# Gated linear attention in chunks: inverses of 32-token blocks, 32x32 tiles, and beta moved into the mask

## The chip, the cores and the metric

One Trainium2 chip, one NeuronCore. The kernel is one program on five engines that run their own instruction queues and meet at semaphores: TensorE (PE, with its weight loads shown as PEld), VectorE (DVE), ScalarE (ACT), GpSimd (POOL) and SyncE (SP), whose queue issues nearly all copies of this program. The metric is device microseconds of the whole program; lower is better.

## The reference, cut to what matters

The program computes attention with a delta rule, then a mixture of experts with one expert per token, then a soft mixture of experts. Only the attention is touched by the change. There are 4 batches x 8 heads = 32 independent sequences of 768 tokens, 48 features each:

```
k_n = k / (norm(k) + 1e-6)
for t in range(S):
    y[t] = q[t] @ state
    v_old = k_n[t] @ state
    state = state + beta[t] * outer(k_n[t], v[t] - v_old)
```

The loop over tokens is replaced by chunks of 64 tokens. Within a chunk the updates depend on each other through a triangular system: with L the strictly lower triangle of beta-weighted key products, the right-hand sides z = v - k_n @ state have to be multiplied by the inverse of (1 + L). All data are float32.

## The kernel before

Attention is one function with one queue per engine. Twelve pairs of chunk steps (m = 0 to 11, CHUNKS = 12, C = 64) cover 768 tokens; index s = 2m + x is one step of 64 tokens, x choosing batches 0 and 1 or batches 2 and 3, so a step handles two batches (the two halves of the 128 partitions, `half(f)`) by eight heads. A slot n of the main loop, which runs on TensorE, ScalarE and VectorE alike, works on three steps at once: `stages(n)` gives a = n (transposes of keys and queries, then the scores), b = n - 5 (the inverse of the chunk's triangle is put together) and c = n - 6 (the state is applied and updated). There are 24 + 6 = 30 slots.

The way of the inverse is long. In stage a, VectorE writes the masked scores of keys and queries to the tile LP. SyncE copies the key part to DRAM (`rows_out`, tensor lt_rows) and gathers the 16x16 diagonal blocks of both steps of a pair into the tile blk (`diagonal_in`). GpSimd inverts the 128 blocks of 16x16 by substitution, some 30 short instructions (`block_inverse`). SyncE copies the inverses to DRAM (tensor inverse_rows) and loads them back in another layout (`inverse_in`, tile TC), VectorE spreads them into block-diagonal form (`spread`, tile T16), and in stage b TensorE doubles the block size from 16 to 32 to 64 (`levels`), with VectorE's `level` (tile EB) and ScalarE's copies (W, TTF) in between. GpSimd also adds the unit diagonal to LP (`add_identity`) and makes the normalised keys k_sb and their product with beta, kb_sb (`keys`).

The order on the two queues that matter here is written out by hand. GpSimd runs, for each m: `keys(m + 1)`, two `add_identity`, `block_inverse(m)`. SyncE runs:

```
for m in range(CHUNKS):
    rows_out(2 * m)
    if m > 0:
        inverse_in(m - 1)
    if m + 2 < CHUNKS:
        sp.wait_ge(ev_tr, 6 * m + 6)
        keys_in(m + 2)
    rows_out(2 * m + 1)
    diagonal_in(m)
    if m > 0:
        values_in(m)
inverse_in(CHUNKS - 1)
```

`keys_in` loads four pieces of keys and four of queries, `values_in` four of values, one per batch, each for eight heads and 64 tokens. On TensorE the first thing in slot n is the transpose of the keys of step n, which waits for kn_rdy, the semaphore of `keys(n // 2)`. A 64x64 matmul uses one quadrant of the array, given by the half of the partitions it reads and the half it writes. Where the loop runs over heads and halves with the same half on both sides (`levels`, and the products with TTF and with LP), two of the four quadrants are in use; the products with the state use all four.

Of the kernel before, what the change touches and what calls it, by code (L numbers as in the profile page):

```python
# [21 lines left out]
P = 128  # L22
# [23 lines left out]
def attention(nc, q, k, v, beta, x_rows, ident):  # L46
# [7 lines left out]

    with ExitStack() as ctx:
# [6 lines left out]
        C = 64  # L62
# [3 lines left out]
        RING, KB_RING = 8, 10  # L66
        BLOCK_STEP = 16 * C + 16
        NB = C // 16

# [4 lines left out]
        tinv_dram = nc.dram_tensor("inverse_rows", [2, P, 16, 32], F32, kind="Internal").ap()  # L74

        k_sb = sb("k_sb", [P, 2, 2, H, DP])
        q_sb = sb("q_sb", [P, 2, 2, H, DP])
        kb_sb = sb("kb_sb", [P, KB_RING, H, DP])
        v_sb = sb("v_sb", [P, 2, 2, H, D])
        KQ = sb("KQ", [P, RING, 2, NPAIR, P])  # L80
        KBT = sb("KBT", [P, 2, NPAIR, P])
        LP = sb("LP", [P, RING, 2, H, C])
        T16 = sb("T16", [P, 2, H, 2, C])
        EB = sb("EB", [P, H, C])
        W = sb("W", [P, 2, H, C])
        TTF = sb("TTF", [P, 2, H, C])
        ZB = sb("ZB", [P, H, D])
        UB = sb("UB", [P, H, D])
        ST = sb("ST", [P, 2, 2, NPAIR, D])
        TC = sb("TC", [P, 2, H, 2, 16])  # L90
        bet_row = sb("bet_row", [16, CHUNKS, 2, C])
        bet = sb("bet", [P, CHUNKS, 2 * H])
# [8 lines left out]
        eye = sb("eye", [P, C])  # L101
        lvl = sb("lvl", [P, 2, C])
        bmask = sb("bmask", [P, NB, 16])

        s_const, s_mz, zeroed = sem("s_const"), sem("s_mz"), sem("zeroed")
        s_beta, s_bt, bet_rdy = sem("s_beta"), sem("s_bt"), sem("bet_rdy")
        k_in, q_in, v_in = ([sem(f"{n}_in{i}") for i in range(2)] for n in "kqv")
        squared, sumsq, root, inv_norm, small = sem("squared"), sem("sumsq"), sem("root"), sem("inv_norm"), sem("small")
        kn_rdy, kb_rdy = sem("kn_rdy"), sem("kb_rdy")
        pe_tr, pe_sc, pe_e, pe_t = sem("pe_tr"), sem("pe_sc"), sem("pe_e"), sem("pe_t")  # L110
        pe_z, pe_u, pe_s, pe_y = sem("pe_z"), sem("pe_u"), sem("pe_s"), sem("pe_y")
        pe_yi = sem("pe_yi")
        ev_tr, ev_sc, ev_e, ev_t = sem("ev_tr"), sem("ev_sc"), sem("ev_e"), sem("ev_t")
        ev_z, ev_u, ev_s, ev_y = sem("ev_z"), sem("ev_u"), sem("ev_s"), sem("ev_y")
        lt_out = [sem(f"lt_out{i}") for i in range(4)]
        lt_rdy, diag_in, inv_step, inverted = sem("lt_rdy"), sem("diag_in"), sem("inv_step"), sem("inverted")
        inv_out, inv_in, ev_16 = sem("inv_out"), [sem(f"inv_in{i}") for i in range(2)], sem("ev_16")
# [14 lines left out]

        @block.tensor
        def _(pe):
            pe.wait_ge(s_const, 1)
            pe.wait_ge(s_beta, 64)
# [3 lines left out]
            pe.wait_ge(bet_rdy, 1)  # L140
            pe.wait_ge(zeroed, 4)

            def turn(bank, rows):
                for p in range(NPAIR):
                    mm = pe.transpose(TS[:, bank, p * P:(p + 1) * P], rows[:, 2 * p:2 * p + 2].rearrange("p h d -> p (h d)"), ident[:, :])  # L145
                mm.then_inc(pe_tr, 1)

            def levels(bank, stationary, moving, done):
                for h in range(H):
                    for f in range(2):  # L150
                        mm = pe.matmul(ET[half(f), bank, h * C:(h + 1) * C], stationary[half(f), h], moving[half(f), h], start=True, stop=True)  # L151
                mm.then_inc(done, 1)

            for n in range(SLOTS):
                a, b, c = stages(n)
                if a is not None:
                    pe.wait_ge(kn_rdy, a // 2 + 1)
                    at_least(pe, ev_sc, a)
                    turn(0, k_sb[:, a // 2 % 2, a % 2])
                if c is not None:  # L160
                    at_least(pe, ev_s, c)
                    for p in range(NPAIR):
                        for g in range(2):
                            for f in range(2):
                                mm = pe.matmul(ZS[half(f), g, p * D:(p + 1) * D], KQ[half(g), c % RING, 0, p, half(f)],  # L165
                                               ST[half(g), c % 2, f, p], start=True, stop=True)
                    mm.then_inc(pe_z, 1)
# [1077 lines left out]
```

## Time and profile before

| | us |
|---|---|
| median of 3 runs | 874.43 (872.31 to 875.65) |
| the profiled execution, its own time | 877.65 |
| its span, first to last instruction | 875.8 |
| busy in the span: PE, PEld | 691.0, 619.4 |
| busy in the span: DVE, ACT, POOL | 226.3, 185.8, 251.7 |
| mean granted clock of TensorE (1.0 is 2.4 GHz) | 0.898 |

The profile is one execution. Busy time counts an engine's instructions, not its waits. Copies issued by SyncE are shown on SPq: the duration there is the time for which the issue held the queue, and the landing is given apart. A matmul in float32 leaves two records. Each view is of the same execution, and times in it count from the start of the span.

### The profile page before, as it was taken

To read this page: it belongs to the slowest core of one execution; us is meant where nothing else is said; L and a number is where in the kernel's file an instruction comes from. 1 tells how busy PE (TensorE), PEld (TensorE's weight loads), DVE (VectorE), ACT (ScalarE), POOL (GpSimd) and SP (SyncE) were. 2 spreads that over 40 slices of the span, in tenths; PEclk is the share of its full clock that TensorE was granted. 3 is DMA by queue.
4 is the path that set the end of the run, shared out by engine and by line. 5 is a ranking of instruction groups with operands and counts; after the bars stand their busy time and mean duration, and the time that the engine had idled before them with its cause. 6 is when DMAs were issued, how large, how long until landed. Compare 5 with 4: busy or idle time off the path is not lost. (4 is left out here: it accounts for less than half of the span.)

```text
span 875.8 us, 24801 instructions
## 1 busy us (share of the span) xinstructions
PE 691.0 (79%) x11082; PEld 619.4 (71%) x11083; DVE 226.3 (26%) x402; ACT 185.8 (21%) x364; POOL 251.7 (29%) x544
## 2 busy tenths in 40 slices
PE   2534977996798689987920489999999999998864
PEld 2424976885797678887410489999999999995422
DVE  2322433532444252532240210110011001105203
ACT  2212322332333233222351200000000000003102
POOL 3366346535644656411027000000000000002640
PEclk9957888997889898997965699999999999999978
DMA  5433543454254333311914640340312404304886
GB/s 94 73 64 66 98 79 72 75 103 82 53 100 83 75 67 71 68 28 60 375 46 156 233 145 4 140 144 0 144 72 72 144 0 144 137 7 145 317 297 217
DMA packets 189372, 95.19 MB, mean 109 GB/s; under 512 B 157536, under 2 KB 180448, under 8 KB 189280
## 3 DMA queue, kind: packets, MB, share of 16 engines
q1 hardware_dynamic: 186976, 88.68, 36.5%
q0 software_dynamic: 2304, 5.13, 1.6%
q8 instruction: 77, 1.26, 0.6%
q14 instruction: 15, 0.12, 0.0%
HBM read 74.50 MB, written 19.28 MB: 107 GB/s over the span
## 5 line engine op out<-in xcount | busy, mean ns | idle before, releaser
L807 PE MATMUL ebank<-xsT,wb 128*128 x768 | 144.9, 349 | 3.9 <-issue 3.8
L807 PEld LDWEIGHTS ebank<-xsT,wb 128*128 128x128 f32 x768 | 141.5, 191 | 5.3 <-issue 5.1
L815 PE MATMUL ebank<-hT,wb 128*128 128x216 f32 x768 | 142.8, 346 | 0.0
L815 PEld LDWEIGHTS ebank<-hT,wb 128*128 128x128 f32 x768 | 140.3, 190 | 0.0
L853 DVE TENSOR_SCALAR hT<-ebank 128x432 f32<-128x432 f32 x48 | 29.2, 608 | 249.0 <-PE ebank L807 249.0
L1160 POOL MEMSET own<- 128x8 f32 x1 | 0.1, 105 | 311.0 <-POOLq L730 311.0
L145 PE MATMUL apair<-ident,k_sb 128*128 128x128 f32 x96 | 21.3, 362 | 72.3 <-POOL k_sb L362 62.7
L145 PEld LDWEIGHTS apair<-ident,k_sb 128*128 128x128 f32 x96 | 13.6, 179 | 76.0 <-POOL k_sb L362 64.0
L393 POOL TENSOR_TENSOR LP<-LP,eye 128x512 f32<-128x512 f32 x24 | 31.4, 1306 | 99.6 <-DMA lt_rows<-LP 99.6
L387 POOL TENSOR_TENSOR inv<-inv,tmp 128x15 f32<-128x15 f32 (+4 forms) x180 | 54.4, 302 | 14.1
L830 ACT COPY yT<-ebank 128x432 f32 x16 | 8.3, 520 | 233.4 <-PE ebank L815 233.4
L386 POOL TENSOR_TENSOR tmp<-blk,inv 128x15 f32<-128x15 f32 (+4 forms) x180 | 53.1, 295 | 14.1
L243 ACT COPY KQ<-apair 128x512 f32<-128x512 f32 x48 | 28.0, 583 | 90.6 <-PE apair L145 88.7
L794 PE MATMUL ebank<-ident,x_rows 128*128 128x128 f32 x72 | 9.9, 302 | 46.1 <-DMA x_rows<-sorted_rows 46.1
L315 DVE TENSOR_TENSOR EB<-apair,lvl 128x512 f32<-128x512 f32 x48 | 33.2, 692 | 40.1 <-PE apair L151 40.1
L794 PEld LDWEIGHTS ebank<-ident,x_rows 128*128 128x128 f32 x72 | 9.2, 158 | 47.0 <-DMA x_rows<-sorted_rows 47.0
L343 DVE TENSOR_TENSOR LP<-apair,mask 128x1024 f32<-128x1024 f32 x24 | 29.4, 1225 | 44.0 <-PE apair L215 29.4
L151 PE MATMUL apair<-T,LP 64*64 64x64 f32 x768 | 35.9, 260 | 2.3 <-issue 0.9
L151 PEld LDWEIGHTS apair<-T,LP 64*64 64x64 f32 x768 | 32.2, 170 | 7.5 <-issue 5.3
L215 PE MATMUL apair<-KQ,KBT 64*64 64x128 f32 x768 | 32.7, 298 | 5.4 <-ACT KQ L243 3.4
L719 POOL DMA_INDIRECT sorted_rows<-x_rows,pos x24 | 23.3, 969 | 46.4 <-ACT x_rows L627 40.6
L326 DVE TENSOR_TENSOR ZB<-v_sb,apair 128x384 f32<-128x384 f32 x24 | 13.3, 553 | 76.5 <-PE apair L165 76.5
(220 smaller groups left out, 1043.9 us busy)
## 6 DMA issues: line engine op xcount, KB each, us to landing
wb<-in_moe_w SPq DMA_DIRECT2D x26, 1536.0 KB, 10.2
lt_rows<-LP SPq DMA_DIRECT2D x48, 128.0 KB, 3.1
x_rows<-in_moe_w SPq DMA_DIRECT2D x4, 1536.0 KB, 12.8
x_rows<-sorted_rows SPq DMA_DIRECT2D x4, 1155.0 KB, 9.7
k_sb<-in_k SPq DMA_DIRECT2D x48, 96.0 KB, 3.2
q_sb<-in_q SPq DMA_DIRECT2D x48, 96.0 KB, 3.1
v_sb<-in_v SPq DMA_DIRECT2D x48, 96.0 KB, 3.0
out<-yT SPq DMA_DIRECT2D x12, 384.0 KB, 4.6
```

The source lines that it names most:

```text
L145: mm = pe.transpose(TS[:, bank, p * P:(p + 1) * P], rows[:, 2 * p:2 * p + 2].rearrange("p h d -> p (h d)"), ident[:, :])
L151: mm = pe.matmul(ET[half(f), bank, h * C:(h + 1) * C], stationary[half(f), h], moving[half(f), h], start=True, stop=True)
L215: mm = pe.matmul(TS[half(f), g, p * P:(p + 1) * P].rearrange("p (w t) -> p w t", w=2), KBT[half(g), a % 2, p, half(f)], KQ[half(g), a % RI ...
L243: act.copy(dst.rearrange("p q n -> p (q n)"), TS[:, n % 3 % 2]).then_inc(ev_tr, 1)
L315: dve.tensor_tensor(EB[:, :, :], ET[:, lv].rearrange("p (h n) -> p h n", h=H), bc(lvl[:, lv].unsqueeze(1), [P, H, C]), ALU.mult).then_inc( ...
L343: dve.tensor_tensor(LP[:, a % RING].rearrange("p w h t -> p h w t"), TS[:, :, :].rearrange("p g (q w t) -> p (g q) w t", q=NPAIR, w=2), bc ...
L386: step(pool.tensor_tensor(x, bc(u[:, j, j + 1:16].unsqueeze(2), [P, *w]), bc(t[:, j, 0:j + 1].unsqueeze(1), [P, *w]), ALU.mult))
L387: step(pool.tensor_tensor(t[:, j + 1:16, 0:j + 1], t[:, j + 1:16, 0:j + 1], x, ALU.subtract))
L393: pool.tensor_tensor(lt, lt, bc(eye[:, :].unsqueeze(1), [P, H, C]), ALU.add).then_inc(lt_rdy, 1)
L807: mm = pe.matmul(bank[b][:, at:at + WIN], wb1[:, half, i, f * P:(f + 1) * P], xsT[:, i, bass.ds(col, WIN)], start=(i == 0), stop=(i == KT ...
L815: mm = pe.matmul(bank[HB + d // PER][:, d % PER * WIN:(d % PER + 1) * WIN], wb2[:, half, f, d * P:(d + 1) * P], hT[:, f, :], start=(f == 0 ...
L853: dve.tensor_scalar(hT[:, at:to].rearrange("p f n -> p (f n)"), bank[b][:, 0:(to - at) * WIN], 0.0, None, ALU.max).then_inc(ev_h[b], 1)
```

## The change

The inverse is no longer doubled to 64. Blocks of 32 tokens are put together from two 16-token inverses, and a chunk of 64 is solved in two steps: the first 32 tokens (u1), their effect taken off the right-hand side of the second 32 (r2, ZB2), then these (u2). Matmuls of this part use 32x32 tiles (`quarter`). Odd heads (g = 1) lie in the other half of the partitions than even heads of the same batch (`f ^ g`), so that loads of keys, queries and beta go by batch and by parity of the head. Beta is multiplied into the mask by ScalarE (MB) and into UB by VectorE; the tile kb_sb, its transposes, the unit diagonal on LP and the spreading disappear. The inverses are written to DRAM in a 32-wide layout with zeros beside them and come back as T16 and its transpose TT16, which TensorE reads directly. The core of the diff:

```diff
 # SyncE
-            def load(dst, src, m, arrived):
-                for b in range(B):
-                    sp.dma_start(dst[half(b % 2), b // 2], src[b, :, m * C:(m + 1) * C, :].rearrange("h p d -> p h d")).then_inc(arrived, 16)
+            def load_swapped(dst, src, m, arrived):
+                for x in range(2):
+                    for f in range(2):
+                        for g in range(2):
+                            sp.dma_start(dst[half(f ^ g), x, g::2, 0:D], src[2 * x + f, g::2, m * C:(m + 1) * C, :].rearrange("h p d -> p h d")).then_inc(arrived, 16)
 
             def keys_in(m):
                 if m < CHUNKS:
-                    for src, dst, arrived in ((k, k_sb, k_in), (q, q_sb, q_in)):
-                        load(dst[:, m % 2, :, :, 0:D], src, m, arrived[m % 2])
+                    at_least(sp, pe_s, 2 * (m - K_RING) + 2)
+                    load_swapped(k_sb[:, m % K_RING], k, m, k_in[m % 2])
+                    at_least(sp, ev_tr, 4 * (m - 2) + 4)
+                    load_swapped(q_sb[:, m % 2], q, m, q_in[m % 2])
...
             def inverse_in(m):
                 sp.wait_ge(inverted, m + 1)
-                sp.dma_start(tinv_dram[m % 2], inv[:, :, :, :].rearrange("p r k c -> p r (k c)")).then_inc(inv_out, 16)
-                sp.wait_ge(inv_out, 16 * m + 16)
+                for j in range(2):
+                    sp.dma_start(tinv_dram[m % 2, j::2, :, :, 16 * j:16 * j + 16].rearrange("p r k c -> p (r k) c"),
+                                 inv[j::2, :, :, :].rearrange("p r k c -> p (r k) c")).then_inc(inv_out, 16)
+                sp.wait_ge(inv_out, 32 * m + 32)
                 for x in range(2):
-                    at_least(sp, ev_16, 2 * (m - 1) + x + 1 if m > 0 else 0)
-                    sp.dma_start(TC[:, x].rearrange("p h k c -> p h (k c)"),
-                                 tinv_dram[m % 2, 64 * x:64 * x + 64].rearrange("(h g) r x -> (g r) h x", g=2 * NB)).then_inc(inv_in[x], 16)
+                    at_least(sp, ev_w, 2 * (m - 1) + x + 1)
+                    whole = tinv_dram[m % 2, C * x:C * x + C].rearrange("(h g) i k c -> k (g i) h c", g=2 * NB)
+                    sp.dma_start(T16[:, x], whole[0]).then_inc(t_in[x], 16)
+                    sp.dma_start(TT16[:, x, 0:NPAIR], whole[1, :, 0:NPAIR]).then_inc(t_in[x], 16)
+                    for f in range(2):
+                        sp.dma_start(TT16[half(f), x, NPAIR:H], whole[1, half(1 - f), NPAIR:H]).then_inc(t_in[x], 16)
...
+            for i in range(2):
+                for j in range(2):
+                    sp.dma_start(flat[P * i:P * i + P, 512 * j:512 * j + 512], zero).then_inc(zero_out, 16)
+            values_in(0)
             for m in range(CHUNKS):
                 rows_out(2 * m)
-                if m > 0:
+                if m == 0:
+                    sp.wait_ge(zero_out, 64)
+                else:
                     inverse_in(m - 1)
-                if m + 2 < CHUNKS:
-                    sp.wait_ge(ev_tr, 6 * m + 6)
-                    keys_in(m + 2)
+                keys_in(m + 2)
                 rows_out(2 * m + 1)
                 diagonal_in(m)
-                if m > 0:
-                    values_in(m)
+                values_in(m + 1)
             inverse_in(CHUNKS - 1)
 # GpSimd
-                pool.tensor_tensor(kb_sb[:, first:first + 2].rearrange("p s h d -> p (s h) d")[:, :, 0:D], ks,
-                                   bc(bet[:, m].unsqueeze(2), [P, 2 * H, D]), ALU.mult).then_inc(kb_rdy, 1)
...
             for m in range(CHUNKS):
                 if m + 1 < CHUNKS:
                     keys(m + 1)
-                add_identity(2 * m)
-                add_identity(2 * m + 1)
                 block_inverse(m)
 # ScalarE
+            def mask_beta(s):
+                at_least(act, ev_sc, s - 1)
+                for h in range(H):
+                    ins = act.activation(MB[:, s % 2, h, 0, :], mask[:, :], ACT.Copy, scale=bet[:, s // 2, s % 2, h:h + 1])
+                ins.then_inc(mb_rdy, 1)
```

TensorE's slot in the new kernel, in its order and without the index arithmetic (the number is that of matmuls; transposes are of 128x128):

```
c: wait ev_s, ev_y;  state_products with keys, then with queries     32 of 64x64, 48 columns -> pe_yi
a: wait ev_tr;       scores                                         16 of 64x64, 128 columns -> pe_sc
c: wait ev_z, ev_w;  u1 = W * ZB, first 32 tokens                   16 of 32x32, 48 columns -> pe_u1
b: wait t_in, ev_w;  LP * T16                                       32 of 32x32, 32 columns -> pe_e
c: wait ev_u1;       r2 = LP * U1                                   16 of 32x32, 48 columns -> pe_r2
b: wait ev_e;        EB * TT16                                      32 of 32x32, 32 columns -> pe_t
c: wait ev_z2;       u2 = W * ZB2, second 32 tokens                 16 of 32x32, 48 columns -> pe_u2
a: turn(a + 1): wait kn_rdy, q_in, ev_sc;  8 transposes             -> pe_tr
c: wait ev_ub;       LP * UB onto the output                        16 of 64x64, 48 columns -> pe_y
c:                   keys * UB, the state's update                  16 of 64x64, 48 columns -> pe_s
```

VectorE's slot is now: ZB, (sums), LP with MB, EB, ZB2, W = TT16 + the product, UB with beta, (the norm's six small steps), the state. ScalarE's is: (square), U1, (root), mask_beta(a + 1), the copies of the two transposes of a + 1, the output rows.

## Rows read from the trace of the kernel before

**Rows 1.** Busy time by stretch: length, busy us and count by engine, clock, DMA, GB/s

```profile
55.60:327.80 272.20, 214.92 (x6072) 196.31 (x6072) 104.68 (x165) 83.33 (x155) 143.28 (x325) 0.86 0.43 81
376.40:409.00 32.60, 27.50 (x997) 26.30 (x991) 9.61 (x14) 8.14 (x15) 0.00 (x0) 0.96 0.09 20
```

**Rows 2.** SyncE timeline, one turn: start, us, what was issued

```profile
207.16 0.34 SPq L478 DMA_DIRECT2D inverse_rows<-inv  x1
209.18 0.99 SPq L482 DMA_DIRECT2D TC<-inverse_rows  x2
210.22 3.26 SPq L446 DMA_DIRECT2D k_sb<-in_k  x4
...
216.23 1.31 SPq L467 DMA_DIRECT2D lt_rows<-LP  x2
220.64 0.36 SPq L474 DMA_DIRECT2D blk<-lt_rows  x1
...
237.72 0.34 SPq L478 DMA_DIRECT2D inverse_rows<-inv  x1
```

**Rows 3.** GpSimd timeline, the same turn: an inverse's first instruction, the keys behind it

```profile
224.94 0.61 POOL L382 TENSOR_TENSOR inv<-i 128x256 f32<-128x256 f32 x1 [3.03 <-DMA blk<-lt_rows]
...
237.65 1.47 POOL L362 TENSOR_TENSOR k_sb<-k_sb,nrm 128x768 f32<-128x768 f32 x1
```

**Rows 4.** DVE timeline: LP of the step whose rows go out at 216.23

```profile
199.67 1.23 DVE L343 TENSOR_TENSOR LP<-apair,mask 128x1024 f32<-128x1024 f32 x1 [1.00 <-PE apair L215]
```

**Rows 5.** SyncE timeline: the first, tenth and twelfth issue of the inverses

```profile
55.60 0.34 SPq L478 DMA_DIRECT2D inverse_rows<-inv  x1
...
327.77 0.34 SPq L478 DMA_DIRECT2D inverse_rows<-inv  x1
...
376.36 0.34 SPq L478 DMA_DIRECT2D inverse_rows<-inv  x1
```

**Rows 6.** Waits between 55.6 and 376.4: total us, times, longest

```profile
PE apair L145 <- POOL k_sb L362: 60.6, 10, 11.3
```

**Rows 7.** Issues on SyncE by line: ns min/median/max, first and last start

```profile
L446 SPq DMA_DIRECT2D k_sb<-in_k x48: 611/635/1235, 2.0 to 303.9; - x48
...
L461 SPq DMA_DIRECT2D bet_row<-in_beta x4: 661/682/838, 7.6 to 9.9; - x4
...
L482 SPq DMA_DIRECT2D TC<-inverse_rows x24: 360/368/1932, 57.6 to 379.6; - x24
```

**Rows 8.** Part 6 of the page, DMA issues: count, KB each, median us to landing

```profile
k_sb<-in_k SPq DMA_DIRECT2D x48, 96.0 KB, 3.2
...
inverse_rows<-inv SPq DMA_DIRECT2D x12, 256.0 KB, 2.0
...
blk<-lt_rows SPq DMA_DIRECT2D x12, 128.0 KB, 3.4
```

**Rows 9.** PE timeline behind the wait for keys, and later in the turn

```profile
208.61 1.12 PE L145 MATMUL apair<-ident,k_sb 128*128 128x128 f32 x4 [7.14 <-POOL k_sb L362]
209.66 1.11 PE L165 MATMUL apair<-ST,KQ 64*64 64x48 f32 x32
...
215.31 0.66 PE L145 MATMUL apair<-ident,q_sb 128*128 128x128 f32 x4
...
223.35 0.68 PE L165 MATMUL apair<-ST,KQ 64*64 64x48 f32 x32
...
224.55 1.15 PE L151 MATMUL apair<-T,LP 64*64 64x64 f32 x32
...
230.92 1.05 PE L215 MATMUL apair<-KQ,KBT 64*64 64x128 f32 x30
```

**Rows 10.** Groups by line, DVE: busy us, mean ns, idle before

```profile
L326 DVE TENSOR_TENSOR ZB<-v_sb,apair 128x384 f32<-128x384 f32 x24 | 13.3, 553 | 76.5 <-PE apair L165 76.5
```

**Rows 11.** SyncE timeline, start of the program

```profile
16.04 2.67 SPq L446 DMA_DIRECT2D v_sb<-in_v  x4
...
37.18 1.31 SPq L467 DMA_DIRECT2D lt_rows<-LP  x2
```

More of the change, by code:

```diff
@@ L139, in _ @@
             mm.then_inc(s_bt, 1)
-            pe.wait_ge(bet_rdy, 1)
[L141 to L152, printed above, removed]
+            pe.wait_ge(zeroed, 4)
@@ new lines, in state_products @@
+            def state_products(c, w, at, first):
+                for p in range(NPAIR):
+                    for g in range(2):
+                        for f in range(2):
+                            mm = pe.matmul(ZS[half(f), g, at + p * D:at + (p + 1) * D], KQ[half(g), c % RING, w, p, half(f ^ g)],
+                                           ST[half(g), c % 2, f, p], start=first or p == 0, stop=first, skip_group_check=True)
+                return mm
+            turn(0)
+            pe.wait_ge(bet_rdy, 1)
@@ L164, in _ @@
                             for f in range(2):
-                                mm = pe.matmul(ZS[half(f), g, p * D:(p + 1) * D], KQ[half(g), c % RING, 0, p, half(f)],
-                                               ST[half(g), c % 2, f, p], start=True, stop=True)
-                    mm.then_inc(pe_z, 1)
-                if a is not None:
-                    pe.wait_ge(kb_rdy, a // 2 + 1)
-                    turn(1, kb_sb[:, a % KB_RING])
-                if b is not None:
-                    pe.wait_ge(lt_rdy, b + 1)
-                    pe.wait_ge(ev_16, b + 1)
-                    at_least(pe, ev_t, 3 * b)
-                    levels(0, LP[:, b % RING, 0], T16[:, b % 2, :, 0], pe_e)
@@ L185, in _ @@
[L185 to L192 removed]
+                                mm = pe.matmul(UY[quarter(f ^ g, 0), g, p * D:(p + 1) * D], W[quarter(f, 0), c % 2, g * NPAIR + p],
+                                               ZB[quarter(f, 0), 0, g * NPAIR + p], start=True, stop=True)
@@ new lines, in _ @@
+                    mm.then_inc(pe_u1, 1)
+                if b is not None:
+                    pe.wait_ge(t_in[b % 2], 64 * (b // 2 + 1))
+                    at_least(pe, ev_w, b)
+                    for p in range(NPAIR):
+                        for g in range(2):
+                            h = g * NPAIR + p
+                            for r in range(2):
+                                for j in range(2):
+                                    mm = pe.matmul(ET[quarter(r ^ g, j), g, p * C2:(p + 1) * C2], LP[quarter(r, j), b % RING, 0, h, C2 * j:C2 * j + C2],
+                                                   T16[quarter(r, j), b % 2, h], start=True, stop=True)
+                    mm.then_inc(pe_e, 1)
@@ new lines, in _ @@
+                if b is not None:
+                    dve.wait_ge(pe_t, b + 1)
+                    dve.tensor_tensor(heads(W[:, b % 2]), heads(TT16[:, b % 2]), pairs(ET[:, :, P:2 * P]), ALU.add).then_inc(ev_w, 1)
+                if c is not None:
+                    dve.wait_ge(pe_u2, c + 1)
+                    dve.tensor_tensor(heads(UB[:, :, :]), pairs(UY[:, :, 0:ZC]),
+                                      bc(bet[:, c // 2, c % 2].rearrange("p (g q) -> p g q", g=2).unsqueeze(3), [P, 2, NPAIR, D]), ALU.mult).then_inc(ev_ub, 1)
@@ L337, in _ @@
                     state = ST[:, c % 2].rearrange("p f q d -> p f (q d)")
[L338 to L347 removed]
+                    dve.tensor_tensor(state, state, UY[:, :, ZC:2 * ZC], ALU.add).then_inc(ev_s, 1)
         @block.gpsimd
```

320 lines of the change are left out of this document (154 added, 166 removed).

## The prediction

> **What bounds the kernel now.** I read the stretches first. The changed function, attention, is over at about 409 us of an 875.8 us span; the rest, some 467 us, is code that the change does not touch [rows 1]. Inside attention no engine is full: in the steady stretch TensorE is busy 214.9 of 272.2 us at a mean granted clock of 0.86, DVE 105, ACT 83, POOL 143 [rows 1]. So something else sets the pace, and the next view is the SyncE queue, which issues the copies in program order.
>
> One turn of its loop takes 207.16 to 237.72, 30.6 us, and is a closed ring [rows 2]. The block inverses of pair m-1 are done and their copy to DRAM is issued (207.16); that lands and the reloads TC are issued 2.02 us later (209.18); they take 1.04 us to issue; then eight loads of keys and queries hold the queue for 6.01 us (210.22 to 216.23); only then does rows_out(2m+1) go out; 4.41 us later it has landed and the gather of the diagonal blocks is issued (220.64); after 4.30 us GpSimd starts the next inverses (224.94, [rows 3]), which take 12.78 us. The sum is 2.02 + 1.04 + 6.01 + 4.41 + 4.30 + 12.78 = 30.56. What rows_out carries had been written by DVE at 199.67 + 1.23 = 200.90 [rows 4], 15.3 us before the queue reached it: the queue is late, not the engines.
>
> Two more views agree. From the first issue of the inverses (55.60) to the tenth (327.77) nine turns take 272.17 us, 30.24 each; the last two turns, in which no keys remain to load, take (376.36 - 327.77) / 2 = 24.3 [rows 5]. The 5.9 us between them is the 6.01 us of issuing, so an issue on this queue is paid in full. And TensorE waits 60.6 us in ten waits for normalised keys [rows 6], which GpSimd makes right behind an inverse (237.65, [rows 3]).
>
> **The change, term by term.** I follow the same ring. The SyncE loop keeps its order; what it issues grows.
>
> *Keys and queries.* Heads are split into even and odd, so each of the eight loads becomes two of half the bytes: sixteen issues per turn. Do halves issue in half the time? The present ones take a median 0.635 us for 96 KB, a beta row copy 0.682 us for 24 KB, and a 128 KB TC reload 0.368 us [rows 7]. Bytes do not order these; all the 64-partition loads sit at 0.6 or more. I take 0.635 for each half: 8 x 0.635 = +5.1 us per turn. Bounds: 0 (if issue goes with bytes) and +6.0 (the 0.75 per issue that this turn really took).
>
> On this the Trainium skill points the other way: "DMA: Bandwidth & Descriptors", section "Issuing engines are not separate DMA queues", calls the time to initiate a DMA usually small beside the DMA itself. By that sentence the further issues would be nearly free; here eight issues hold the ring 6.01 us, about twice the 3.2 us in which one lands [rows 2, 8], so the trace does not agree.
>
> *The inverses' way out and back.* Out: one copy of 2 KB rows becomes two of 64-byte pieces. The old one lands in 2.0 us, and the gather of 64-byte pieces in 3.4 [rows 8]; with a first issue of 0.64 and about 0.6 for sharing the engines I take 4.6 us in place of 2.0 (bounds 2.6 and 7). Back: four copies per chunk set, T16, TT16 and two half copies of TT16, where there was one TC; at a mean 0.56 (between 0.368 and 0.635, [rows 7]) that is 2.2 per set, 4.5 for both, in place of 1.04.
>
> *A new wait, and this is the large term.* T16 is now read by TensorE straight from the copy, with two buffers, so the reload for x = 1 waits until ev_w of the set two earlier: the sum W that DVE writes in slot 2m+2. That slot cannot begin before the inverses end: turn(2m+2) needs keys(m+1), which GpSimd runs behind them. Queued behind this waiting copy are the sixteen loads, rows_out(2m+1) and the gather that the next inverses wait for. So the ring now passes through a slot. From the end of the inverses: keys 1.5 [rows 3]; eight transposes at the lower clock that follows a long wait (four take 1.12 at 208.61 and 0.66 at 215.31), 2.2; pe_y and pe_s, two sets of four-quadrant matmuls at 1.1 cold, 2.2; two state products, 2.2; by now 6.6 us after the restart the clock is back at its upper level, as it was 6.7 us after the restart at 208.61; scores 1.0; u1 0.7; pe_e 1.0; DVE's EB 0.6; pe_t 1.0; DVE's W 0.5 [rows 9, 10]. Sum 12.9 us. The 32x32 matmuls stand in no row: 32 records on four quadrants take 0.68 warm, 32 on two quadrants 1.15 [rows 9]; I place u1 at the first, the two sets of 64 on four to eight small tiles between. EB and W (256 columns) are scaled from 0.55 for 384 [rows 10], with 0.1 to wake. Bounds: 9.6 if all of it ran warm and densely, 16 if small tiles ran one behind another. The first branch, out 4.6 and x = 0 back 2.2, ends at 6.8 and is hidden under it. The gate is thus +10.9 us over the 2.0 of now.
>
> *A turn* gains 10.9 + (2.2 - 1.04) + 5.1 = 17.2 us, 30.2 to 47.4.
>
> *What falls away.* Beta in the mask removes GpSimd's second product of the keys, kb_sb, and its transposes; the unit diagonal and its GpSimd pass go; two doubling levels, TTF and DVE's spread go too. On TensorE a slot loses seven two-quadrant sets, while small-tile and four-quadrant sets come in: about 2.7 us per slot by the same prices. None of this stands in the ring except inside the gate, where it is already counted; GpSimd's inverse is unchanged. ACT's eight small products with beta run while TensorE waits for keys; without that cover they would add some 2 us to a slot. The load of keys now frees its buffer late (pe_s), but by a slot that ends long before.
>
> *Start and end.* Before rows_out(0), 24 issues end at 18.7 (16.04 + 2.67), about 0.7 each; there will be 48, zeros included, ending near 33. Then rows_out(0) and sixteen loads: rows_out(1) at about 45.9 in place of 37.18 [rows 11], +8.7 (bounds 0 and 12). After the last inverses three slots remain; they are shorter but their T comes later: -4 (bounds -9 and 0).
>
> *Sum.* Turn m = 1 has no gate yet: 2.6 + 3.5 + 5.1 = +11.2. Turns 2 to 9: 8 x 17.2 = +137.6. Turn 10 has no keys to load: 12.1. Turn 11 has neither keys nor a slot that waits for keys: 2.6 + 3.5 = 6.1. With 8.7 and -4 the sum is +171.7 us. The profiled execution took 877.65 us by its own time, 3.2 more than the median of 874.43; it becomes 1049.4, and the median 874.43 + 171.7 = 1046. The bounds together (a turn +8.1 to +21.5) run from 945 to 1096.
>
> **Rivals.**
> - *Half loads issue for half.* The key term is 0 and the start gains about 3: 1046 - 9 x 5.1 - 5.7 = 994. For it: 128-partition copies do issue in 0.37. Against it: the 24 KB copies take 0.68 [rows 7]. That the gate is not last (W is there before x = 0 is reloaded) gives 11.2 per turn and nearly the same, 992.
> - *Faster: the slots' own work is the limit.* If the queue reached rows_out(2m+1) before DVE had written it, a pair of slots would set the turn, and with 2.7 us less per slot eleven turns would fall by 59, to 815. For it: TensorE busy 79% of the stretch [rows 1]. Against it: this decides only from the point where slots end 15.3 us later than they do [rows 2, 4], while the change moves the queue further back. The Trainium skill, "TensorEngine Tiling (Array Packing)", section "Theoretical Speedup", promises up to four times for 32-row operands, which would favour this case; no row here shows 32-row tiles.
> - *No change.* The gate would have to cost nothing and halves to issue for half; then 2.6 + 3.5 a turn is left, eleven times that still +67. I see no cancelling gain of that size.
>
> **How the numbers follow.** A measurement of this kernel tells about 0.5% from no change. The forecast, full issue price and a gate, has 0.75, with 1000 to 1090 as its own range; cheap halves or no gate 0.17; a faster kernel 0.05; no change 0.02; the last 0.01 is a cost above all bounds. So faster 0.05, same 0.02, slower 0.93. The time is that of the likeliest, 1046. The range goes down to 985, below the 992 and 994 of the second case, and up to 1090.
>
> **What would show it.** Right: in the SyncE view, a gap of several us between the first four T copies and the second four, ending with DVE's W; then sixteen issues of about 0.64; turns near 47 us; TensorE's wait for keys over 25 us a turn; attention ending near 580; the 467 us behind it unchanged. Wrong: loads issuing at 0.35, the second four copies right behind the first, or turns set by anything but this ring, such as the landing of the 64-byte pieces.

## The result and the profile after

The changed kernel takes 1042.84 us (median of four runs, 1039.54 to 1043.5), against 875.04 us for the kernel before beside it (872.31 to 879.24): a ratio of 1.190, 95% interval 1.186 to 1.194. Slower, as forecast, and 3 us from the predicted 1046. The profiled execution spans 1041.5 us, 165.7 more than before.

Stretches after: from the first to the tenth issue of the inverses, and the three slots behind the last. Columns as in [rows 1]; the instructions are TensorE's, its weight loads, DVE, ACT, POOL, then the granted clock.

```profile
61.20:473.10 411.90, 157.96 (x6416) 139.69 (x6416) 86.78 (x178) 78.71 (x229) 97.86 (x298) 0.68 0.36 60
537.30:574.80 37.50, 20.86 (x864) 18.69 (x864) 7.86 (x16) 2.87 (x6) 0.00 (x0) 0.50 0.17 24
```

All four compute engines are busy for less time than in the same nine turns before, and the stretch is 139.7 us longer. TensorE's share falls from 79% to 38%, its mean granted clock from 0.86 to 0.68. An engine is not the reason; the queue is. One turn of SyncE after (at 49.7 us the longest of them), to be laid beside [rows 2]:

```profile
284.14 1.66 SPq L473 DMA_DIRECT2D inverse_rows<-inv  x2
288.92 0.36 SPq L479 DMA_DIRECT2D T<-inverse_rows  x1
289.33 0.58 SPq L480 DMA_DIRECT2D TT<-inverse_rows  x1
289.95 1.27 SPq L482 DMA_DIRECT2D TT<-inverse_rows  x2
298.13 0.36 SPq L479 DMA_DIRECT2D T<-inverse_rows  x1
298.54 1.36 SPq L480 DMA_DIRECT2D TT<-inverse_rows  x1
299.94 1.24 SPq L482 DMA_DIRECT2D TT<-inverse_rows  x2
301.22 7.68 SPq L443 DMA_DIRECT2D k_sb<-in_k  x8
308.94 5.23 SPq L443 DMA_DIRECT2D q_sb<-in_q  x8
314.21 1.30 SPq L461 DMA_DIRECT2D lt_rows<-LP  x2
318.64 0.37 SPq L468 DMA_DIRECT2D blk<-lt_rows  x1
...
333.84 1.64 SPq L473 DMA_DIRECT2D inverse_rows<-inv  x2
```

Between the first four T copies and the second four the queue stands still for 6.9 us (291.22 to 298.13). What it stands for is in the same window on the other engines (PE and DVE, in order of time):

```profile
285.59 1.12 PE L159 MATMUL apair<-ident,k_sb 128*128 128x128 f32 x4 [19.66 <-POOL k_sb L385]
...
296.97 0.59 PE L224 MATMUL apair<-TT,EB 32*32 32x32 f32 x27 [1.97 <-issue]
...
297.68 0.42 DVE L360 TENSOR_TENSOR W<-TT,apair 128x256 f32<-128x256 f32 x1 [2.76 <-PE apair L224]
```

TensorE restarts on the keys that GpSimd made behind the inverses, runs its slot, DVE's W ends at 298.10, and 0.03 us later the waiting copy is issued. Then come sixteen loads, and only then the rows for the next gather. The waits (us in total, times, longest), SyncE's from 0 to 590 and TensorE's from 61.2 to 537.3; the last answers to [rows 6]:

```profile
SPq L473 <- POOL inv L406: 125.8, 12, 14.6
SPq L479 <- DMA inverse_rows<-inv: 41.3, 12, 4.5
SPq L479 <- DVE W L360: 37.0, 9, 6.9
```

```profile
PE apair L159 <- POOL k_sb L385: 194.1, 10, 20.2
```

The half loads' issues (count, ns min/median/max), answering to [rows 7]: half the bytes, and the same price for each.

```profile
L443 SPq DMA_DIRECT2D k_sb<-in_k x96: 601/617/2055, 0.8 to 446.9; - x96
L443 SPq DMA_DIRECT2D q_sb<-in_q x96: 606/617/1661, 6.2 to 452.8; - x96
```

Read off the times at which the inverses are issued (61.17, 102.08, ..., 473.12, 506.41, 537.30 after; [rows 5] before), the extra time divides so:

| part | before | after | difference | predicted |
|---|---|---|---|---|
| to the first issue | 55.60 | 61.17 | +5.6 | +8.7 |
| turn 1 | 28.50 | 40.91 | +12.4 | +11.2 |
| turns 2 to 9 | 243.67 | 371.04 | +127.4 | +137.6 |
| turn 10 | 23.65 | 33.29 | +9.6 | +12.1 |
| turn 11 | 24.94 | 30.89 | +6.0 | +6.1 |
| from the last issue to the end | 499.4 | 504.2 | +4.8 | -4 |
| sum | 875.8 | 1041.5 | +165.7 | +171.7 |

And a mean turn (nine turns before, turns 2 to 9 after), from the issue of the inverses on:

| step | before | after | predicted after |
|---|---|---|---|
| first T copy issued | 2.06 | 5.30 | 4.6 |
| second set of T copies issued | right behind | 12.2 | 12.9 |
| loads start | 3.38 | 14.88 | 15.1 |
| loads of keys and queries | 6.08 | 12.49 | 11.2 |
| rows out to the gather's issue | 4.26 | 3.79 | unchanged |
| gather to the end of the inverses | 16.53 | 15.22 | unchanged |
| the turn | 30.24 | 46.38 | 47.4 |

Attention ends at 574.8 in place of 410.0; what lies behind it takes 466.7 in place of 465.8. One sign did not come: TensorE's wait for keys was to be over 25 us a turn and is 19.4 (194.1 in ten). The rest of a turn, the two slots with the waits inside them, is then 27.0 us, against 24.2 before (30.24 less 6.06 [rows 6]).

### The profile page after: what moved, and what is told of

Read it like the earlier page. It is cut to its first block and busy times, and to the rows that moved or that the text cites. A ratio compares the mean times of both kernels' runs of the same rounds, so it can differ in the third digit from the quotient of the medians.

```text
span 1041.5 us, 26414 instructions
## 1 busy us (share of the span) xinstructions
PE 626.4 (60%) x11754; PEld 553.3 (53%) x11755; DVE 206.5 (20%) x426; ACT 178.6 (17%) x462; POOL 188.9 (18%) x492
## 5 line engine op out<-in xcount | busy, mean ns | idle before, releaser
L400 POOL TENSOR_TENSOR inv<-i 128x256 f32<-128x256 f32 x12 | 7.3, 612 | 346.0 <-DMA blk<-lt_rows 346.0
L370 DVE TENSOR_TENSOR ST<-ST,apair 128x384 f32<-128x384 f32 x24 | 13.3, 554 | 217.9 <-PE apair L249 217.9
L405 POOL TENSOR_TENSOR inv<-inv,tmp 128x15 f32<-128x15 f32 (+4 forms) x180 | 49.6, 276 | 14.1
L404 POOL TENSOR_TENSOR tmp<-blk,inv 128x15 f32<-128x15 f32 (+4 forms) x180 | 47.4, 263 | 14.1
L272 ACT ACTIVATE MB<-mask,bet 128x64 f32<-128x64 f32 x192 | 48.3, 335 | 0.0
L166 PE MATMUL apair<-ST,KQ 64*64 64x48 f32 x1536 | 41.0, 278 | 0.3 <-ACT x_rows L299 0.2
L224 PE MATMUL apair<-TT,EB 32*32 32x32 f32 x1536 | 24.4, 219 | 27.6 <-DVE EB L353 19.6
L184 PE MATMUL apair<-KQ 64*64 64x128 f32 x768 | 34.5, 325 | 8.2 <-ACT KQ L267 6.0
L166 PEld LDWEIGHTS apair<-ST,KQ 64*64 64x64 f32 x1536 | 38.3, 194 | 0.8 <-issue 0.6
L347 DVE TENSOR_TENSOR LP<-apair,MB 128x1024 f32<-128x1024 f32 x24 | 29.3, 1221 | 44.6 <-PE apair L184 44.6
L214 PE MATMUL apair<-U,LP 32*32 32x48 f32 x768 | 18.3, 238 | 32.7 <-ACT U L291 28.9
L806 PE MATMUL ebank<-ident,x_rows 128*128 128x128 f32 x72 | 10.2, 308 | 45.9 <-DMA x_rows<-sorted_rows 45.9
## 6 DMA issues: line engine op xcount, KB each, us to landing
wb<-in_moe_w SPq DMA_DIRECT2D x26, 1536.0 KB, 10.1
```

The costliest lines, as they stand in the source:

```text
L166: mm = pe.matmul(ZS[half(f), g, at + p * D:at + (p + 1) * D], KQ[half(g), c % RING, w, p, half(f ^ g)], ST[half(g), c % 2, f, p], start=fi ...
L184: mm = pe.matmul(TS[half(r), g, p * P:(p + 1) * P].rearrange("p (w t) -> p w t", w=2), KQ[half(g), a % RING, 0, p, half(r)], KQ[half(g), a ...
L224: mm = pe.matmul(ET[quarter(f, j), g, P + p * C2:P + (p + 1) * C2], EB[quarter(f, j), h], TT16[quarter(f, j), b % 2, h], start=True, stop= ...
L272: ins = act.activation(MB[:, s % 2, h, 0, :], mask[:, :], ACT.Copy, scale=bet[:, s // 2, s % 2, h:h + 1])
L347: dve.tensor_tensor(LP[:, a % RING].rearrange("p w h t -> p h w t"), TS[:, :, :].rearrange("p g (q w t) -> p (g q) w t", q=NPAIR, w=2), MB ...
L404: step(pool.tensor_tensor(x, bc(u[:, j, j + 1:16].unsqueeze(2), [P, *w]), bc(t[:, j, 0:j + 1].unsqueeze(1), [P, *w]), ALU.mult))
```

## The experiments

The theory is the prediction's: a closed ring in SyncE's program order, paid per issue, with a gate through a TensorE slot. Ratios are to the kernel before on the same chip. A turn's length is the mean over turns 1 to 9 for the kernel before and run 3, and over turns 2 to 9 for the changed kernel and its variants, unless others are named.

**1. The gate away.** T16 and TT16 get four buffers, so that a set waits for the W of four sets earlier in place of two.

```diff
-        T16 = sb("T16", [P, 2, H, C2])
-        TT16 = sb("TT16", [P, 2, H, C2])
+        T16 = sb("T16", [P, 4, H, C2])
+        TT16 = sb("TT16", [P, 4, H, C2])
...
-                    at_least(sp, ev_w, 2 * (m - 1) + x + 1)
+                    at_least(sp, ev_w, 2 * (m - 2) + x + 1)
...
```

> The changed kernel with four buffers of T16 and TT16 in place of two, so that a reload waits for the W of four sets earlier and never for slot 2m+2. Theory (ring of the SyncE queue with a gate): in the changed kernel the second four copies of T start 12.1 us after the inverses end, on average over turns 2 to 9; without the gate they follow the first four, at about 4.8 + 2.3 = 7.1 us, as in turn 1, which had no gate and took 40.9 us against a mean of 46.4. Nine turns (2 to 10) lose about 5.0 to 5.5 us each: 1043 - 45 to 50, so 993 to 998 us. Rival (the copies' landing or the slots' own work sets the turn, the wait only fills time that is there anyway): unchanged within 1%, 1033 to 1053.

Measured: 1018.86 us, ratio 1.162 (1.155 to 1.168). The turn falls by 2.2 us (46.38 to 44.18), not by the 6.0 that the prediction gives the gate alone. SyncE's wait for W is gone, and the second set leaves 8.4 us after the inverses are issued in place of 12.2: it still stands behind the way out and the first set. The eight copies also hold the queue longer (its timeline, turn 2):

```profile
107.28 0.37 SPq L480 DMA_DIRECT2D T<-inverse_rows  x1
107.69 0.58 SPq L481 DMA_DIRECT2D TT<-inverse_rows  x1
108.31 2.49 SPq L483 DMA_DIRECT2D TT<-inverse_rows  x2
110.84 0.61 SPq L480 DMA_DIRECT2D T<-inverse_rows  x1
111.49 0.58 SPq L481 DMA_DIRECT2D TT<-inverse_rows  x1
112.12 2.15 SPq L483 DMA_DIRECT2D TT<-inverse_rows  x2
```

Two half copies take 2.49 and 2.15 us; in turn 2 of the changed kernel they took 1.27 and 1.24. In the mean of turns 2 to 9 the eight take 6.4 us in place of 5.5. So the loads start only 3.2 us sooner, and they take 13.36 in place of 12.49: the gate stood partly in the shadow of all this.

**2. The loads out of the ring's way.** In the changed kernel keys_in goes behind the gather; nothing is removed.

```diff
-                keys_in(m + 2)
                 rows_out(2 * m + 1)
                 diagonal_in(m)
+                keys_in(m + 2)
```

> The changed kernel with one line of the SyncE loop moved: the sixteen loads of keys and queries are issued behind the gather of the diagonal blocks in place of ahead of rows_out(2m+1). Theory: the sixteen issues (12.5 us a turn) then lie under the inverses' 12 us and leave the ring; turns 1 to 9 fall from 46.4 to about 34, as turn 10, which has no loads, showed with 33.3; with 11 us less before the first inverse that is 9 x 12.5 + 11 = 124 us less, 919 us. The loads now land later, and ScalarE's square of the keys waits for them in slot 2m+3; if that comes late, a turn is up to 2 us longer, 935. Rival (the loads cost time by their bytes on the DMA engines, wherever they stand): unchanged or under 2% faster.

Measured: 934.7 us, 1.066 (1.060 to 1.072). The same instructions in another order give back 108 of 168 us: it is their place on the queue that costs, not the copying.

**3. The split alone, in the kernel before.** The same bytes into the same places, each load of keys and queries in two halves.

```diff
-                    sp.dma_start(dst[half(b % 2), b // 2], src[b, :, m * C:(m + 1) * C, :].rearrange("h p d -> p h d")).then_inc(arrived, 16)
+                    for g in range(2):
+                        sp.dma_start(dst[half(b % 2), b // 2, g::2], src[b, g::2, m * C:(m + 1) * C, :].rearrange("h p d -> p h d")).then_inc(arrived, 16)
...
```

> The kernel before with one part of the change alone: each load of keys and of queries is split into even and odd heads, sixteen issues of 48 KB per pair in place of eight of 96 KB, to the same places and with the same bytes; values stay whole. Theory (an issue costs 0.64 us of the ring whatever its bytes): nine turns and the first load inside the loop get 5.1 us longer each, the start about 2: 875 + 53 = 928 us, with 917 to 940 as bounds. Rival (issue time goes with the bytes): unchanged, 870 to 880.

Measured: 943.4 us, 1.077 (1.071 to 1.082), above the bounds of 917 to 940. One turn of it, SyncE, beside [rows 2]:

```profile
176.63 0.99 SPq L484 DMA_DIRECT2D TC<-inverse_rows  x2
177.66 5.90 SPq L447 DMA_DIRECT2D k_sb<-in_k  x8
183.61 6.31 SPq L447 DMA_DIRECT2D q_sb<-in_q  x8
189.96 1.88 SPq L469 DMA_DIRECT2D lt_rows<-LP  x2
```

The loads go from 6.1 to 12.4 us a turn, the turn from 30.24 to 36.11, and the first inverses come 9.8 us later. This rival of the prediction, halves that issue for half, is out: the split alone costs some 68 us.

**4. Eight of the sixteen loads on another queue.** In the changed kernel ScalarE issues the queries of pairs 2 to 11.

```diff
+                if n % 2 == 0 and n // 2 + 2 < CHUNKS:
+                    queries_in(n // 2 + 2)
...
-                    load_swapped(q_sb[:, m % 2], q, m, q_in[m % 2])
+                    if m < 2:
+                        load_swapped(q_sb[:, m % 2], q, m, q_in[m % 2])
```

> The changed kernel with the eight loads of queries of chunk pairs 2 to 11 issued from ScalarE's queue, at the end of the even slots, in place of SyncE's; same copies, same bytes, same DMA engines. Theory (what counts is the time for which the SyncE queue is held): nine turns lose the 5.2 to 6.3 us of eight issues, and so does the start: 1043 - 58 = 985 us. Rival (the DMA engines' work on these bytes is the limit): unchanged, 1033 to 1053. A third possibility, that the issues stall ScalarE inside the gate, would give part of it back; they stand in slot 2m, whose successor waits for keys, so I expect none of that.

Measured: 980.7 us, 1.118 (1.111 to 1.125). The data still move; only the issuing left SyncE, and 62 us came back. The price has not vanished: ScalarE is held 5.30 to 6.52 us by such a group.

**5. The ring opened in the changed kernel, by order alone.** Rows out, loads, rows out, gather, and only then the T copies.

```diff
                 rows_out(2 * m)
+                keys_in(m + 2)
+                rows_out(2 * m + 1)
+                at_least(sp, inverted, m)
+                diagonal_in(m)
                 if m == 0:
                     sp.wait_ge(zero_out, 64)
                 else:
                     inverse_in(m - 1)
-                keys_in(m + 2)
-                rows_out(2 * m + 1)
-                diagonal_in(m)
```

> The changed kernel with the SyncE loop in another order: rows_out(2m), the loads, rows_out(2m+1), the gather of the diagonal blocks (behind the inverses of pair m-1, whose input tile it overwrites), and only then the copies of the inverses. Theory: the next inverses no longer wait for the copies of the last ones and for the loads; what is left is the queue's own round: gather 0.4, out 5.3, first four T copies 2.3, wait for W until 11.4, second four 2.3, values 3.1, rows_out 1.3, loads 12.5, rows_out and its landing 4.0, together about 34.6 us a turn in place of 46.4; ten turns make 1043 - 118 = 925 us, 905 to 945. Rival (the slots or the inverses set the turn): unchanged, or, with the queue out of the way, a turn of about 20 us and some 790 us.

Measured: 915.29 us, 1.045 (1.040 to 1.049); most turns near 34.

**6. The same order in the kernel before.** Both row copies and the gather go ahead of the reloads and the loads.

```diff
                 rows_out(2 * m)
+                rows_out(2 * m + 1)
+                at_least(sp, inverted, m)
+                diagonal_in(m)
                 if m > 0:
                     inverse_in(m - 1)
...
-                rows_out(2 * m + 1)
-                diagonal_in(m)
```

> The kernel before with the same new order of the SyncE loop and nothing else: rows_out(2m), rows_out(2m+1), gather, copies of the inverses, loads, values. Theory: its ring of 30.2 us was the queue's order too; the queue's own round is only some 18 us here, so the two slots of TensorE (about 22 to 23 us) become the bound: eleven turns fall by 7 us, 875 - 79 = 796 us, 785 to 820. Rival (slots wait for keys for another reason, or the landing of rows_out sets the turn wherever it is issued): less than 2% faster, 858 or more.

Measured: 821.83 us, 0.941 (0.935 to 0.948): just above the forecast of 785 to 820, and faster than both kernels, by the order of a few lines. The turn falls to 25.05 us (turns 2 to 10), and attention ends at 351.7 instead of 410.0. SyncE's waits, 55 to 350, and then one of the kernel before, 55 to 410:

```profile
SPq L467 <- DVE LP L343: 39.7, 10, 5.0
...
SPq L478 <- POOL inv L388: 5.5, 1, 5.5
```

```profile
SPq L478 <- POOL inv L388: 102.8, 12, 12.7
```

Now the queue waits for the rows that DVE writes; before, it came to them 15.3 us late. It waits once for the inverses, where the kernel before does in every turn. The granted clock from 75.6 to 301 is 0.98.

**7. Everything together, in the changed kernel.** The order, four T buffers, queries on ScalarE, values issued while the inverses land (four value buffers).

```diff
-        RING, K_RING, V_RING = 8, 6, 3
+        RING, K_RING, V_RING = 8, 6, 4
...
+                if between is not None:
+                    values_in(between)
                 sp.wait_ge(inv_out, 32 * m + 32)
```

> The changed kernel with that order, four buffers of T16 and TT16, the loads of queries of pairs 2 to 11 on ScalarE's queue, and the values issued while the inverses' way out lands (four buffers of values). Theory: the SyncE queue's round is then gather 0.4, out and values 5.0, eight T copies 7.0, rows_out 1.3, keys 6.2, rows_out and landing 4.0, about 24 us a turn, with two slots of TensorE (some 19 us) under it: 45 + 11 x 24 + 35 us of attention and the 467 behind it, 815 to 840 us, faster than both kernels. If the eight T copies or the landing of the 64-byte pieces take longer when they meet the loads, up to 28 us a turn and 870 us. Rival (copies are limited by the DMA engines, not by the queue's order): little better than 980 us.

Measured: 895.2 us, 1.023 (1.019 to 1.027), far from the expected. ScalarE and TensorE in one slot show one reason:

```profile
194.52 5.49 ACTq L281 DMA_DIRECT2D q_sb<-in_q  x8
200.05 0.48 ACT L309 COPY x_rows<-apair 128x384 f32<-128x384 f32 x1 [5.56 <-issue]
...
200.67 1.96 PE L166 MATMUL apair<-ST,KQ 64*64 64x48 f32 x64 [4.92 <-ACT x_rows L309]
```

With the ring open, ScalarE is on the path: eight issues in front of its output copy keep TensorE waiting for 4.92 us.

**8. The queries behind the output copy, in two groups of four.** The cut is against run 7.

```diff
...
-                if n % 2 == 0 and n // 2 + 2 < CHUNKS:
-                    queries_in(n // 2 + 2)
                 if c is not None:
                     act.wait_ge(pe_y, c + 1)
...
+                if n // 2 + 2 < CHUNKS:
+                    queries_in(n // 2 + 2, n % 2)
```

> The changed kernel with the new order, four buffers of T16 and TT16 and values issued early, as in the run with everything, but with the queries' eight issues on ScalarE's queue cut into two groups of four, each behind the output rows' copy in place of ahead of it. In that run the eight issues held ScalarE 5.5 us ahead of this copy and TensorE waited 4.9 us for it. Theory: this is 5 to 6 us of a turn of 33; ten turns make 895 - 50 = 845 us, still above the kernel before in its new order (822). Rival (the slot's end has slack): 890 or more.

Measured: 868.4 us, 0.990 (0.987 to 0.993). Place and size of the groups give 27 us of run 7; the change is then about level with the kernel before (1% under it), and 47 us behind the reordered one.

**9 and 10. The same two moves on the reordered kernel before.** Run 9 is run 6 with queries on ScalarE and early values in three buffers; run 10 leaves the queries on SyncE.

```diff
 def inverse_in(m, between=None):
...
+                if between is not None:
+                    values_in(between)
                 sp.wait_ge(inv_out, 16 * m + 16)
```

> The kernel before with the new order, its loads of queries of pairs 2 to 11 on ScalarE's queue, and the values (three buffers) issued while the inverses land. Theory: TensorE's two slots already are the bound with the order alone, so nothing more is gained: within 1.5% of that run. If the queue still were the bound there, these 5 us a turn would show as up to 50 us less.

> The kernel before in the new order, and the values (three buffers) issued while the inverses' copy to DRAM lands, with the queries left on SyncE's queue. With the queries on ScalarE's queue besides, it took 842 us against 822 of the order alone; if the cause was ScalarE being held by the issues, this one is at or below 822, by up to 15 us, as the queue no longer waits for ZB (9 us in three waits) nor twice for landings (24 us). If it was the earlier values, it stays near 840.

Measured: 841.53 us, 0.962 (0.957 to 0.967), and 838.36 us, 0.954 (0.949 to 0.960), both slower than run 6 (run 9 was expected within 1.5% of it). Run 10 has the early values alone and loses 16.5 of run 9's 19.7 us, and the two intervals overlap: the early values carry the loss, and nothing clear is left for the queries. Waits of DVE from 60 to 350, run 10 and then run 6:

```profile
DVE T L310 <- DMA TC<-inverse_rows: 19.1, 10, 3.3
```

```profile
DVE T L309 <- DMA TC<-inverse_rows: 5.6, 4, 1.8
```

Four value issues ahead of TC bring TC later than DVE wants it. That this is all of the 16.5 us was not separated.

**11. The reordered kernel before without the later loads.** Left out: the loads of keys, queries and values from pair 2 on; it computes on the first two pairs' data.

```diff
-                        load(dst[:, m % 2, :, :, 0:D], src, m, arrived[m % 2])
+                        if m < 2:
+                            load(dst[:, m % 2, :, :, 0:D], src, m, arrived[m % 2])
```

> The kernel before in the new order, with the loads of keys, queries and values of pairs 2 to 11 left out: these pairs compute on the data of the first two, so the output is not the reference's. What is asked is the length of a turn when the queue has nothing but the inverse's way to carry. If two slots of work on TensorE are then the bound, a turn is 22 to 23 us (25.3 in the new order with the loads), some 795 us in all. If a turn stays at 25, something else is.

Measured: 822.66 us, 0.939 (0.933 to 0.944), which looks as if loads cost nothing. They do cost: attention ends at 336.1 in place of 351.7, with turns of 23.3 (2 to 10). Behind attention TensorE executes 2430 matmul records instead of run 6's 2334 and takes 485 us instead of 466: with other data the routed part has more to do, so only attention may be compared. In its steady stretch

```profile
170.00:285.00 115.00, 112.26 (x3685) 104.89 (x3683) 59.49 (x89) 46.95 (x87) 79.58 (x179) 1.00 0.29 56
```

TensorE is busy 97.6% of the time at the full clock: that is the floor of the old slots, some 11.5 us each.

**12. Run 7 without the later loads.** Left out: the loads of queries beyond pair 1, of values beyond pair 3, of keys from pair 6 on. With them the wait for a free key buffer moves from SyncE to GpSimd.

```diff
-                    load_swapped(k_sb[:, m % K_RING], k, m, k_in[m % 2])
+                    if m < K_RING:
+                        load_swapped(k_sb[:, m % K_RING], k, m, k_in[m % 2])
...
-                if 0 <= m < CHUNKS:
-                    at_least(sp, ev_z, 2 * (m - V_RING) + 2)
+                if 0 <= m < V_RING:
```

> The changed kernel in the new order with four buffers of T16 and TT16, and with the loads of queries and values of the later pairs and of keys of pairs 6 to 11 left out (they compute on earlier data, so the output is not the reference's). The late turns, 7 to 10, are what is asked. By the prediction's prices a slot of the change is 2.7 us shorter than a slot of before: a turn of 18 to 20 us there, against 22 to 23 of the same cut of the kernel before. Rival: the longer chain inside a slot (first half, its effect, second half, each with a copy between) eats what the tiles save: 22 us or more.

Measured: 873.75 us, 0.996 (0.993 to 0.999), again with 2430 matmul records and 484 us behind attention, which itself ends at 387.0. Its turns 4 to 10 take 24.9 to 29.6 us, 27.8 in the mean: the rival's 22 or more. TensorE over one slot, and then two of its waits from 150 to 350:

```profile
296.22 1.11 PE L159 MATMUL apair<-ident,k_sb 128*128 128x128 f32 x4 [3.50 <-POOL k_sb L386]
...
304.49 0.26 PE L205 MATMUL apair<-T,LP 32*32 32x32 f32 x11 [1.29 <-issue]
...
305.39 0.74 PE L224 MATMUL apair<-TT,EB 32*32 32x32 f32 x63 [0.21 <-DVE EB L353]
...
308.50 0.68 PE L232 MATMUL apair<-ZB,W 32*32 32x48 f32 x18 [2.18 <-issue]
309.11 1.11 PE L159 MATMUL apair<-ident,k_sb 128*128 128x128 f32 x4
```

```profile
PE apair L159 <- POOL k_sb L386: 21.1, 6, 3.5
...
PE apair L224 <- issue: 12.9, 6, 2.4
```

From 296.22 to 309.11 a slot takes 12.9 us, though 63 records of small matmuls (a matmul leaves two) take only 0.74 us. It is the longest of six first slots of a pair from 158 to 309, which take 10.1 to 12.9 us, 11.8 in the mean, about as long as the old ones; a pair's second slot takes 14.6 to 17.7, with a wait of 3.5 for keys at its end. Inside the slot shown TensorE stands 1.29 and 2.18 us "issue", waiting for no engine and no copy of the program. From 155 to 321 it is busy 111.0 of 166.0 us at a granted clock of 0.75; 32.6 us are such pauses and 21.1 waits for keys. Run 11 has 1.0 and 0.2 us of these in its 115.

## Why the prediction was right

**The ring was right.** The turn was put at 47.4 us and came to 46.4. Runs 2, 3 and 4 each moved or added issues alone, and the time followed the issues in SyncE's order each time; runs 5 and 6 opened the ring, and both kernels gained. What the way out and the eight copies cost was read from the trace; no run takes them away. That the total came within 3 us is luck: by the first table turns 2 to 9 came 10.2 us below their forecast, the end 8.8 above, the start 3.1 and turn 10 2.5 below, and in a turn the loads' 1.3 more than forecast stands against the inverse's 1.3 less.

**Keys and queries: right in kind, 1.3 us a turn too small.** +5.1 was predicted, +6.4 came (12.49 against 6.08), and +6.4 in run 3 too, without the rest of the change (its turn grew by 5.9). The median is 0.617 us per half as against 0.635 for a whole, but some issues are held up to 2.06 us, and a median times a count leaves those out; even the upper bound, +6.0, was too low. Against the Trainium skill's "usually small" for the time to initiate a DMA ("DMA: Bandwidth & Descriptors", "Issuing engines are not separate DMA queues"), runs 3 and 4 stand with some +68 and -62 us for issues alone. The same section of the Trainium skill also says that issuing from a second engine saves the issuing time and nothing else; run 4 agrees, with a turn shorter by 5.4 us, about what eight issues take.

**The gate: there, at its place, but with a smaller price of its own.** The second copies leave 12.2 us after the inverses are issued (12.9 predicted), with W as the releaser. Part of that agreement is luck: on average 1.5 of the 12.2 us, and 3.3 in the turn shown, are TensorE's pauses before W ("issue", as L224's 1.97 above), which the prediction did not have; the steps that it priced took less than it gave them (two state products 1.2 us for 2.2 in that turn). Yet the rival "the gate is not last" said that 6.0 us a turn would go without it, and run 1 gave 2.2. What failed there is the price of the first branch: out 4.6 and copies back at 0.56 each. In run 1 the way out took 5.31 and the eight copies 6.4 instead of 4.5, so the loads started at 11.7 and not at 9.1, and then took 0.9 longer. That rival's 992 is therefore 1019 as run 1 measured it.

**Inverse and gather: not unchanged.** The gather came 0.5 us sooner and the inverse behind it ended 1.3 us sooner per turn. In the stretch of [rows 1] and from 64 to 550 after, GpSimd's small products and sums took a mean 299 and 305 ns before (L386, L387) and 263 and 276 after (L404, L405). The trace of before shows where the difference sits: eleven of these 270 instructions run mostly beside DVE's spread and take 0.77 us longer than the same ones elsewhere, 8.4 us in nine turns, while those beside any other DVE instruction take no longer (7 ns at most). The spread (from 0 to 330):

```profile
L309 DVE TENSOR_TENSOR T<-TC,bmask 128x1024 f32<-128x1024 f32 x18 | 23.8, 1321 | 0.0
```

The change has no spread, so some 0.9 of the 1.3 us a turn come from an instruction that the prediction let fall away with nothing for the ring. The rest is open.

**Shorter slots: wrong, and nearly harmless here.** "About 2.7 us per slot" fewer was priced from matmul durations. TensorE's busy time did fall by some 2 us per slot: run 12's share is 18.6 us of its mean turn, run 11's 22.7 (estimates from 111.0 of 166.0 and 97.6%). But the slots did not get shorter; the pauses and waits that run 12 shows took the place of the work. TensorE's clock was lower there too, 0.75 against 1.00, and no run separates the two. The Trainium skill, "TensorEngine Tiling (Array Packing)", section "Theoretical Speedup", gives up to four times for dimensions of 32 or less. No run here measures that gain by itself; run 12's 63 records in 0.74 us are quick, and the gaps between sets decide the slot. The error did not hurt the sum because slots are off the ring but for the gate. It does show in the tail, +4.8 for -4: three slots in 37.5 us at a granted clock of 0.50, the 1.2 GHz level, against 0.96 in [rows 1], after TensorE had waited 7.82 us for the last TT16 copies; how much each took is not separated. It also bears on the misses of runs 7 and 8: run 8's turns 2 to 10 take 28.0 us, as long as run 12's 27.8 without the later loads, so behind the ring the new slots, with their waits, set a longer turn than the old ones' 23.3.

**Start.** 5.6 instead of 8.7: the 48 issues ahead of the first rows were sized with 0.7 each, and the halves took 0.65 (5.2 us for eight).

The one faster rival, slots as the limit, was excluded by [rows 2, 4] for the right reason. Once the queue is out of the way slots do set the time (run 6); but with the turns of 27.8 us that run 12 shows for the new ones, that rival would have come out near the time of before, as run 8 does, and not at 815.

## What to carry to other kernels

Draw the closed ring through a queue's program order before pricing a change: what stands between the end of one stage and the issue that starts the next is paid each turn as far as no other branch covers it (the gate's 6.0 us were worth 2.2), and here an issue's price went with the copy and not with its bytes. Try first to move issues behind the ring's own copies: here that gave 5.9% to the kernel before and 12% to the changed one, and showed which bound comes next. Where an experiment leaves out data and a later part depends on them, compare stages and not totals.

## What the runs showed of the hardware beyond what was expected

- A copy of 48 KB onto 64 partitions holds the SyncE queue for a median 0.617 us, one of 96 KB for 0.635.
- The same issue does not always take the same time. The second set's two TT16 halves take 1.24 us in all nine turns of the changed kernel in which W holds them back (2 to 10), and 1.24 to 2.56, 1.96 in the mean, in the same turns of run 1, where they follow the first set at once. The first set's vary in both (1.27 to 2.41 and 1.27 to 2.49), and single loads reach 2.06 us; what decides is open.
- Small matmuls can outrun TensorE's supply of instructions. In run 12 records of 32x32 matmuls go by in about 12 ns each, but from 155 to 321 TensorE pauses 21 times for 0.4 to 2.5 us, nine times some 128 matmul records after the last pause, else about two or three times that. In the trace's DMA packets every one of these pauses ends 1.2 to 1.5 us after a 16 KB packet of the instruction queue has ended; in the changed kernel, from 61 to 537, all 27 pauses of 0.4 us or more end 1.2 to 1.8 us after one, while waits for another engine or a copy end 0.1 to 34 us after one. In run 12 such packets end 3.4 us or more apart, 37 of them for 4704 matmul records and as many weight loads. The pauses are read from this as waits for instructions; no run tried to remove them.
- A DVE product of two tiles in SBUF (the spread) slowed GpSimd's small products and sums beside it by 0.77 us each (0.87 in run 6); the other DVE instructions beside them did not (7 ns at most; none in run 12, where DVE is busy 37% of the time).
